# The transposing store of four attention steps moved from ScalarE's queue to SyncE's, with a new order of loads and slots

## The edit

The four stores of a group are issued by SyncE (`move_y`, which has the old `read_x` behind them) and no longer by ScalarE. For each group SyncE now issues in the order `ru`, store and read of y, `v`, `r`; before, `v` and `r` of both groups came behind the read of group 1. In `AT_STEP` kk0, kk1, kv0 and kv1 and also t0 and y1 go one slot later; y0 and t1 stay.

```diff
-    AT_STEP = (-5, -4, 0, 5, 7, 10, 12, 13, 14, 15, 17, 19, 23, 20, 25)
+    AT_STEP = (-5, -4, 0, 5, 7, 10, 12, 14, 15, 16, 18, 19, 24, 21, 25)
...
-                def read_x(c, g):
+                def move_y(c, g):
+                    by_feature = y_mid[g].rearrange("(a q e) (b i) -> a b e q i", a=2, q=NQ, b=2)
+                    for a in range(2):
+                        sp.wait_ge(yt_ready, y_copied(c, g) - 1 + a)
+                        if a == 0 and c > 2:
+                            sp.wait_ge(x_read[g], 16 * (c - 2))
+                        for half in range(2):
+                            sp.dma_start(by_feature[a, a ^ half], Yf[HB * half:HB * half + D, a].rearrange("p q m i -> p q (m i)")
+                                         ).then_inc(y_written, 16)
                     sp.wait_ge(y_written, 64 * (moved_at(c, g) + 1))
...
-                    if N in MOVED:
+                    for g in BOTH:
                         if c < NC:
-                            load_ru(c, 0)
-                        read_x(N, 0)
+                            load_ru(c, g)
+                        if N in MOVED:
+                            move_y(N, g)
                         if c < NC:
-                            load_ru(c, 1)
-                        read_x(N, 1)
-                        if c < NC:
-                            for g in BOTH:
-                                load_r(c, g)
-                                load_v(c, g)
-                    else:
-                        for g in BOTH:
-                            load_ru(c, g)
                             load_v(c, g)
                             load_r(c, g)
...
                         nc.scalar.copy(Yf[0:PP, a], src).then_inc(yt_ready, 1)
-                    by_feature = y_mid[g].rearrange("(a q e) (b i) -> a b e q i", a=2, q=NQ, b=2)
-                    if c > 2:
-                        act.wait_ge(x_read[g], 16 * (c - 2))
-                    for a in range(2):
-                        act.wait_ge(yt_ready, y_copied(c, g) - 1 + a)
-                        for half in range(2):
-                            act.dma_start(by_feature[a, a ^ half], Yf[HB * half:HB * half + D, a].rearrange("p q m i -> p q (m i)")
-                                          ).then_inc(y_written, 16)
```

## The computation

```python
for t in range(S):                                    # per batch and head
    y[:, :, t] = einsum('bhd,bhde->bhe', rt, state + u * kt outer vt)
    state = wt[..., None] * state + kt outer vt
x = y.transpose(0, 2, 1, 3).reshape(B * S, 384)       # (3072, 384)
h = x @ w_in;  x = (max(h, 0) + alpha * min(h, 0)) @ w_out      # d_ff 2048
h = x @ w_in2; out = (h * clip(h + 3, 0, 6) / 6) @ w_out2
```

## Where the time went without the edit

| | |
|---|---|
| median of 3 | 951.49 us (951.46 to 951.81) |
| the profiled execution's own time, and its span | 951.46 us, 949.5 us |
| mean granted clock of TensorE | 0.991 |
| TensorE busy | 932.7 us, 98% |
| VectorE, ScalarE, GpSimd busy | 581.2, 315.7, 49.4 us |
| waits of TensorE for `xh` (L1123 <- ACT L563) | 1.9 us, 2 times |

### One profiled run, no edit

How to read it: one execution, slowest core, us unless ns; L and a number is a source line. 1 busy time by engine, 2 the same in 40 slices (tenths; PEclk the granted TensorE clock), 3 DMA queues, 4 the chain that set the end, 5 groups by cost and what they waited for, 6 DMA issues and landing times.

```text
span 949.5 us, 23711 instructions
## 1 busy us (share of the span) xinstructions
PE 932.7 (98%) x10660; PEld 779.2 (82%) x10660; DVE 581.2 (61%) x887; ACT 315.7 (33%) x612; POOL 49.4 (5%) x38
## 2 busy tenths in 40 slices
PE   7989999999999999999999999999999999999998
PEld 6889888887888888788888888888888888888887
DVE  6778858846764876488456884544445444445443
ACT  5764552435254333524332321222122212212211
POOL 0000000000000000000007840000000000000000
PEclk7999999999999999999999999999999999999999
DMA  6871070055015303500134330010010100000000
GB/s 189 251 217 39 25 208 35 3 156 153 24 53 172 108 3 118 178 35 3 31 99 156 100 117 1 0 67 1 1 67 1 62 5 1 34 1 0 34 1 34
DMA packets 28884, 66.05 MB, mean 70 GB/s; under 512 B 3088, under 2 KB 12816, under 8 KB 28784
## 3 DMA queue, kind: packets, MB, share of 16 engines
q1 hardware_dynamic: 22128, 61.39, 20.5%
q10 hardware_dynamic: 6656, 3.15, 1.3%
HBM read 51.95 MB, written 12.58 MB: 68 GB/s over the span
## 4 chain that ended last, share of the span: by engine, by line
PE 83%; DMA 2%; ACT 1%; ACTq 1%; DVE 0%; issue 0%; DVEq 0%
PE banks L1123 38%; PE banks L1139 37%; PE banks L996 4%; PE banks L1046 2%; DMA y_mid_dram<-Yf 2%; PE banks L1023 1%; PE banks L1009 1%; DMA x<-y_mid_dram 1%; ACTq L558 1%; PE banks L1157 0%; ACT Yf L551 0%; ACT Yt L544 0%; PE banks L1079 0%; ACT xh_even L563 0%; ACT A L524 0%
## 5 line engine op out<-in xcount | busy, mean ns | idle before, releaser
L1139 PE MATMUL banks<-gh,wsp 128*128 128x512 f32 (+1 forms) x1236 | 393.7, 376 | 0.2 <-DVE gl L865 0.2
L1139 PEld LDWEIGHTS banks<-gh,wsp 128*128 128x128 f32 x1236 | 228.0, 188 | 42.2 <-DVE gl L865 0.4
L1139 PE MATMUL banks<-gl,wsp 128*128 128x512 f32 (+1 forms) x618 | 230.4, 373 | 0.0
L870 DVE SCALAR_TENSOR_TENSOR pos<-pos,banks 128x512 f32<-128x512 f32 x96 | 66.1, 688 | 174.9 <-ACT pos L617 174.9
L617 ACT ACTIVATE pos<-banks,three 128x512 f32<-128x512 f32 x96 | 66.3, 690 | 286.8 <-PE banks L1123 286.8
L1123 PE MATMUL banks<-xh_even,wsp 128*128 128x512 f32 (+1 forms) x672 | 153.7, 364 | 2.1 <-ACT xh_even L563 1.9
L1123 PE MATMUL banks<-xh_odd,wsp 128*128 128x512 f32 x576 | 147.9, 392 | 0.0
L854 DVE SCALAR_TENSOR_TENSOR pos<-neg,minus_slopes,pos 128x512 f32<-128x512 f32 (+1 forms) x112 | 78.5, 701 | 99.8 <-ACT pos L608 99.7
L1123 PEld LDWEIGHTS banks<-xh_even,wsp 128*128 128x128 f32 x672 | 114.0, 188 | 23.2 <-ACT xh_even L563 2.8
L1139 PEld LDWEIGHTS banks<-gl,wsp 128*128 128x128 f32 x618 | 116.4, 188 | 19.7
L1123 PEld LDWEIGHTS banks<-xh_odd,wsp 128*128 128x128 f32 x576 | 107.0, 188 | 22.3
(11 more groups left out here) (88 smaller groups left out, 645.6 us busy)
## 6 DMA issues: line engine op xcount, KB each, us to landing
stage<-in_w_dram SPq DMA_DIRECT2D x32, 384.0 KB, 3.2
K<-in_k_dram SPq DMA_DIRECT2D x12, 448.0 KB, 3.7
W<-in_w_dram SPq DMA_DIRECT2D x12, 448.0 KB, 4.0
R<-in_r_dram SPq DMA_DIRECT2D x12, 448.0 KB, 7.1
KU<-in_k_dram SPq DMA_DIRECT2D x11, 448.0 KB, 3.9
A<-in_r_dram SPq DMA_DIRECT2D x11, 448.0 KB, 5.6
V<-in_v_dram SPq DMA_DIRECT2D x12, 384.0 KB, 6.9
xin<-x_dram SPq DMA_DIRECT2D x6, 768.0 KB, 4.9
```

The costliest lines, as they stand in the source:

```text
L870: nc.vector.scalar_tensor_tensor(out=pos[:, j], in0=pos[:, j], scalar=6.0, in1=psum[i % HR], op0=ALU.min, op1=ALU.mult).then_inc(g_ready, 1)
L1139: last = nc.tensor.matmul(psum[YBANK + window][:, 0:n], w_[a][:, window * 128:(window + 1) * 128], g_[b], start=(f == 0 and j == 0), stop= ...
```

## On the chip

Run time went up by 1.5%.

| | before | after |
|---|---|---|
| median | 951.65 us (951.46 to 952.96, 4 runs) | 967.21 us (962.91 to 968.54, 4 runs) |
| ratio, 95% interval | | 1.0152 [1.0117, 1.0188] |
| profiled execution's own time, and its span | 951.46 us, 949.5 us | 965.42 us, 963.5 us |
| mean granted clock of TensorE | 0.991 | 0.986 |
| TensorE busy | 932.7 us | 935.1 us |

The kernel became 1.5% slower. Lines after 320 of the old kernel moved: `hidden` is L1115 (was L1123), `result` L1131 (L1139), the cast to `xh` L555 (L563), the stores L330 (ScalarE's L558).

A forecast was written before the change was run, and what follows sets the result against it. The prediction took TensorE to bound the kernel. Longer waits from the slots, 2.9 us, plus 0.3 us per step for the loads and little on kk and kv made +3.7 us: 955.2 us, range 952.6 to 958.2.

The forecast's parts named there:

- The bound and the path: TensorE bounds the kernel; at a step's end only group 1's y trip through DRAM shows, two waits, 1.9 us.
- The term of the loads: Group 1's stores behind v, r and ru on SyncE's queue, about 650 KB: trip 0.3 us longer per step.
- The reason given for that term: On SyncE's queue group 1's stores stand behind loads, where before they had their own queue; 0.3 us per step.
- The term of the slots: y1 one slot later starts trip 2.0, 0.7 and 1.4 us later in steps 3, 4, 2; waits 2.9 us more.
- The small expectations: Some 2 us of issuing per group off ScalarE is worth little; little also on kk and kv.
- the trip off the path: New slots hide group 1's trip, SyncE's stores leave sooner, both waits vanish: 949.3 us; faster by over 0.2%: 0.08.

## Looking back

### Why the prediction was wrong

The main cause: the new order of loads puts v and r of group 0 (832 KB) in flight together with ru of group 1 (all three are inputs of the next step), just when the small stores of y of group 1 must reach DRAM. With that order alone the kernel took 963.6 us, 1.0096 [1.0059, 1.0133] of before; with everything changed but that order it took 955.5 us, 1.0014 [1.0000, 1.0028]. So this part alone gives about 9 us. The whole change gave 1.0152 [1.0117, 1.0188]; what is above 1.0096 appeared only together with the new order, and no run resolves it.

- **The bound and the path were right.** The prediction said that only gaps in front of TensorE's matmuls can change, and that the gap at the end of a step is the trip of y of group 1: PSUM, `Yf`, DRAM, back, cast, then the next unit's first tile. TensorE's waits for that cast went from 1.9 to 10.7 us, and step 3, which had 1.2 us of slack, waits as well. The direction, slower, was right, and the time that was forecast, 955.2 us with at most 958.2, was far too low for the 967.2 us measured.

- **The term of the loads was mis-sized: this is the step that failed.** The prediction saw that the stores of group 1 would now go out behind v, r and ru, put that at "about 650 KB", and gave it 0.3 us per step. The bytes are 1,280 KB: the page of the profile gives 384 and 448 KB for each issue, and one issue is one group's load, not two groups'. The price was not worked out from any row. The last store landed 6.3, 6.4 and 7.4 us after its issue in steps 2, 3 and 4, where the kernel before had 3.8, 4.7 and 5.0: 1.7 to 2.5 us more per step and not 0.3. The trace of the kernel before could have given the size: while the stores and then the read of that trip were under way in step 4 the DMA engines moved 178 and 205 GB/s and were busy for 60% and 63% of the time, so 832 KB more are 2.6 to 2.9 us of their full time, as an estimate. With the mean of 2.2 us measured in place of 0.3, the sum of the prediction comes to +9.5 us, 961 us; of the 6.2 us that are then still missing, 3.4 are the clock, below.

- **The reason given for that term was also wrong.** It said that the stores would suffer because they lose a queue of their own. That isn't where the landing gets longer. With the stores issued by ScalarE in its own queue and all else of the change in place the kernel took 966.0 us, and the stores landed in 6.8, 5.8 and 7.3 us; with the stores in SyncE's queue and the old order of loads it took 955.5 us, and they landed in 4.3, 4.3 and 3.9. What counts for the landing is how much is under way, not in which queue. The queue has a smaller price of its own: in the profiled executions the last store, issued by SyncE behind the three loads, left 1.3 and 0.9 us later in steps 2 and 3 than from ScalarE's queue, counted from the copies, and at the same time in step 4. The times of the two kernels overlap (962.9 to 968.5 us and 962.6 to 969.2). The Trainium skill has the rule, in "DMA: Bandwidth & Descriptors", section "Issuing engines are not separate DMA queues": DMAs run on the same 16 engines and interleave, whichever engine started them. These runs agree with it, by the landings just given.

- **It grows with the loads in flight.** With only v of group 0 moved ahead, 832 KB in flight instead of 448, the kernel took 958.1 us, 1.0027 [1.0010, 1.0044], with landings of 5.0, 5.9 and 6.3 us. So it isn't r alone, though r reads the same rows of DRAM as ru. Whether it is the bytes or the number of loads, no run tells.

- **The term of the slots was over-sized.** The prediction had y1, the matmuls that end y of group 1, one slot later; this was to start the trip 0.7 to 2.0 us later and to lengthen the waits by 2.9 us. With the new slots alone the waits rose by 1.8 us, from 1.9 to 3.7, as the trip didn't keep its length: from the copies to the arrival of the read it took 10.7 and 10.6 us in steps 2 and 4 and not 11.6 and 11.0. The time was 1.0012 [0.9999, 1.0025] of before, which the runs don't tell from no change. Whether the slots cost more on top of the new order of loads stays open: the change with its old slots took 963.8 us (962.5 to 965.8) and the whole change 967.2 us (962.9 to 968.5), and these spreads, of runs taken apart, overlap.

- **A term was missing: the clock behind a wait.** After the waits of steps 2 and 3 the granted clock averaged 0.77 over 7.3 us, that is, part of it at 1.2 GHz, and the first tile took 3.58 and 3.16 us; behind the two waits of the kernel before it took 2.35 and 2.37. This and what followed came to 3.4 us of the 14.0 us between the two profiled spans. The way from the last matmuls of y of group 0 to that tile, with the waits in it, got 9.1 us longer. After the wait of step 4, 3.3 us long as well, the clock stayed at 1.00, so this loss needn't be the same in each execution. The times after spread over 5.6 us; that this is the reason isn't shown. 1.5 us more stand before the first changed step and are no part of the cause.

- **The small expectations held.** ScalarE was relieved of the issuing, and no gain shows: with new slots and SyncE's stores but the old loads the time was 955.5 us against 955.1. The way in which the prediction said it might end faster, with the trip off the path, did not come about in any run.

What is not settled is where the stores lose the time among the loads, in the DMA engines' turns, at the DRAM or at the on-chip memory; no run here tells these apart.

### What to carry to other kernels

Before a load is moved ahead of its old place, look at what else is in flight at that time: a small transfer on the critical path pays for loads that nobody needs yet, and a queue of its own doesn't save it. Price it from the bytes of every issue in flight and from the GB/s that the trace shows in that stretch, divided by the busy share of the DMA engines, and check whether the KB of a row are one issue's or one tile's. Here r and v had time enough behind the last read of y, and moving them ahead gained nothing.

### What the runs showed of the hardware that was not expected

- Four stores of 96 KB (the last of the four) landed in 3.8 to 5.0 us beside 448 KB of loads, 5.0 to 6.3 us beside 832 KB, and 5.1 to 8.6 us beside 1,280 KB. The ranges for 448 and 1,280 KB hold stores from either queue.
- The granted clock fell behind some waits of TensorE and not behind others of the same length. It fell behind one of 1.8 us (step 3 of the change with the stores back on ScalarE: 0.76 over the next 7.0 us, first tile 3.9 us), and it stayed at 1.00 behind one of 3.7 us (step 3 of the change with its old slots, first tile 2.37 us) and one of 2.6 us (step 3 of the order of loads alone, 2.33 us). Where it fell, the stretch up to the second tile behind it took 1.5 to 2.5 us longer than the 6.8 us at 1.00. Waits of 0.5 to 1.6 us (slots alone, old order of loads, and the kernel before) were followed by tiles of 2.33 to 2.37 us, with no fall.
